# Queries and keys transposed as one tile, their halves and one-hots put in place by DMA

## The chip, the cores and the metric

The kernel runs on one core of a Trainium2 chip. The metric is device time in microseconds (us), median of three runs. A core has five engines that work side by side and wait for each other through semaphores: TensorE (PE; matrix products and transposes, into PSUM), ScalarE (ACT), VectorE (DVE), GpSimd (POOL) and SyncE (SP, which here only issues DMAs). PSUM has eight banks of 512 floats per partition. POOL does not read PSUM in this kernel.

## The reference

Attention within clusters, then two feed-forward stages. Only the first is changed.

```python
q_assign = np.argmax(np.einsum('bhsd,hcd->bhsc', q_n, c_n), axis=-1)   # q_n, c_n: normalised
k_assign = np.argmax(np.einsum('bhsd,hcd->bhsc', k_n, c_n), axis=-1)
mask = q_assign[:, :, :, None] == k_assign[:, :, None, :]
scores = scale * np.matmul(q, k.transpose(0, 1, 3, 2))
scores = np.where(mask, scores, -1000000000.0)
attn = softmax(scores)                       # written out in the reference
attn_out = np.matmul(attn, v)
# then: a mixture of experts (8 experts, the best one per token), and a dense feed-forward of width 2048
```

There are 2 x 8 = 16 heads, 768 tokens, 64 numbers per head and token, 16 clusters.

## The kernel before, in words

All products run on numbers split in two: a high half (rounded to the fast 32-bit type, fp32r) and a low half (the rest), with the products high x high, high x low and low x high added up. A head has 6 tiles of 128 tokens (QT), handled in two groups of 3 (HALF); a group of 3 tiles is 384 columns and fills a PSUM bank.

For a head, the operands of the scores stand in `qk_t`, transposed (64 numbers of the head down the partitions, tokens along the columns), in four blocks of 6 tiles, for each of two buffers u:

- A1: query high in rows 0 to 63, query low in rows 64 to 127; B1: key high in both. One product A1 x B1 gives both products with key high.
- A2: query high in rows 0 to 63 and 16 rows of one-hots; B2: key low and 16 rows of one-hots. The product A2 x B2 gives query high x key low, and the mask (a large negative number where the clusters differ).

How they are made before: POOL splits q and k of a head into `halves`, high and low side by side (`split_operands`, L416 and L418). TensorE transposes these 12 tiles in four batches of 3 into PSUM bank 7 (`operands`, L1157), and ScalarE copies each batch into A1 (scaled by 1/8) or B1 (`copy_operand`, L578). POOL copies query high to A2 (`copy_queries`, L444). After the cluster scores, SyncE moves key low from B1 to B2 and then key high to the lower rows of B1 (`move_keys`, L333 and L335). The cluster scores are 8 products (L1170); ScalarE copies them out (L592), TensorE transposes them (`cluster_rows`, L1177), VectorE and POOL find for each token the best cluster in four steps (L824, L829, L449 on POOL and L835, L839), TensorE transposes the one-hots into bank 7 (`onehots`, L1185), and ScalarE copies them in four pieces of 16 rows into A2 and B2, each with its scale and bias (`copy_onehot`, L586).

The order is written out by hand: each engine has its own program, and `attend(h)` is a head's pass on it, in six slots s. In slot s TensorE transposes two of 12 blocks of probabilities (L1215), computes a tile of scores (head h for s < 2, head h + 1 from s = 2 on; L1201, L1202), and multiplies the probabilities of the slot before with the values (L1231, L1229); ScalarE copies the high half of the transposed probabilities (L623) and does one exponential (L597); VectorE subtracts for the low half (L898) and takes one row maximum (L850). In between, `attend(h)` prepares operands, clusters and one-hots: those of head h + 2, and the one-hot transposes and copies of head h + 1. The finished output of three blocks is multiplied back to token order in slots 1 and 4 (`outputs_back`, L1243) and normalised by VectorE (L876).

The transposes of slot 0 need the first three exponentials of the head, those of slot 3 the other three. Bank 7 is shared in turn by operand batches, cluster scores and one-hots. `scores(h + 1, 0)` in slot 2 is the first instruction that needs the operands and one-hots of head h + 1. Value products of head h need POOL's split of the values (`split_values`, L426 and L428), which waits for the last value product of head h - 2, since it writes the same buffer; SyncE's load of the values of a later head (L311) waits for that split.

SyncE also loads q and k (L307, L308), and in some heads a 1 MB piece of the first expert's weights (L327) or, for h = 12 in its loop, writes finished outputs (L345). Its DMAs are issued strictly in the order of its program.

## Time and profile before

| | us |
|---|---|
| median of 3 runs | 861.78 (860.75 to 864.77) |
| the profiled execution's own time | 861.11 |
| its span in the trace | 859.0 |
| start of the first probability transposes | 30.21 |
| from head to head in the attention | 18.39 |

The profile is one execution. A row of a timeline gives start and length in us; instructions of TensorE are pipelined, so that the start of the next row, not the length, says what one costs. PEld is the load of TensorE's stationary operand, which runs beside it. An idle time in brackets stands before the row and names what ended it.

### The profile page before, as it was taken

How to read it: one execution, taken by the hardware profiler on the slowest of the kernel's cores; microseconds unless marked ns; L12 is line 12 of the kernel's file. 1: busy time of each engine (PE TensorE's matmuls, PEld its weight loads, DVE VectorE, ACT ScalarE, POOL GpSimd, SP SyncE). 2: the span in 40 equal slices, each digit the busy share in tenths (PEclk: the TensorE clock that was granted, in tenths of full speed). 3: DMA queues.
4: the chain of work that ended last, by engine and by line, in shares of the span. 5: the costliest groups of instructions: out<-in, count | busy, mean ns of one | idle time of the engine just before them, and what ended most of it. 6: DMA issues, size and time to landing. Idle time of an engine off the chain costs nothing.

```text
span 859.0 us, 13727 instructions
## 1 busy us (share of the span) xinstructions
PE 807.1 (94%) x4343; PEld 678.5 (79%) x4344; DVE 434.4 (51%) x766; ACT 397.3 (46%) x787; POOL 350.6 (41%) x390
## 2 busy tenths in 40 slices
PE   4999999999999974999999999999999999999995
PEld 3788888888888863788888888877888888888883
DVE  4677777777777786321222122224445444554442
ACT  3778888878888854422322232212223222232222
POOL 6345646355553105668965865866000100010001
PEclk9899999999999996999999999999999999999998
DMA  4323533312420208679977958865000100010001
GB/s 101 100 96 105 172 104 95 95 46 56 146 55 19 74 21 309 213 232 342 337 276 227 341 214 282 305 200 192 2 0 1 50 1 0 1 50 1 0 1 49
DMA packets 45427, 105.42 MB, mean 123 GB/s; under 512 B 5200, under 2 KB 12880, under 8 KB 44368
## 3 DMA queue, kind: packets, MB, share of 16 engines
q1 hardware_dynamic: 29584, 60.92, 21.9%
q0 software_dynamic: 15808, 44.04, 15.5%
q8 instruction: 20, 0.33, 0.2%
q14 instruction: 15, 0.12, 0.0%
HBM read 92.37 MB, written 6.29 MB: 115 GB/s over the span
## 4 chain that ended last, share of the span: by engine, by line
PE 82%; ACT 8%; issue 4%; DVE 3%; DMA 0%; POOL 0%; ACTq 0%; DVEq 0%; POOLq 0%
PE ps L1456 15%; PE ps L1443 15%; PE ps L1382 12%; PE ps L1402 12%; PE ps L1215 6%; PE ps L1170 3%; PE ps L1201 3%; PE ps L1231 3%; PE ps L1202 3%; PE ps L1229 3%; ACT qk_t L586 2%; PE ps L1157 2%; ACT prob L597 2%; PE ps L1392 2%; ACT p_t L623 2%
## 5 line engine op out<-in xcount | busy, mean ns | idle before, releaser
L391 POOL TENSOR_TENSOR weights<-raw_w,weights 128x2048 fp32r<-128x2048 f32 x34 | 157.2, 4626 | 53.2 <-DMA weights<-in_moe_w 36.9
L1456 PE MATMUL ps<-weights,g_t 128*128 128x512 f32 x576 | 141.2, 395 | 2.5 <-DVE g_t L1129 2.5
L1443 PE MATMUL ps<-y_t,weights 128*128 128x512 f32 x576 | 139.4, 392 | 0.0
L1456 PEld LDWEIGHTS ps<-weights,g_t 128*128 128x128 f32 x576 | 107.5, 188 | 27.1 <-DVE g_t L1129 4.2
L1443 PEld LDWEIGHTS ps<-y_t,weights 128*128 128x128 f32 x576 | 108.2, 188 | 23.7
L898 DVE TENSOR_TENSOR p_t<-ps,p_t 128x384 fp32r<-128x384 f32 x192 | 99.1, 552 | 53.7 <-ACT p_t L623 51.3
L1382 PE MATMUL ps<-weights,x_t 128*128 x456 | 111.4, 401 | 2.8 <-DVE x_t L1062 1.7
L1402 PE MATMUL ps<-weights,h_t 128*128 x456 | 109.6, 396 | 1.7 <-issue 1.7
L559 POOL DMA_INDIRECT out<-y_sb,order_u x12 | 11.7, 978 | 241.5 <-ACT y_sb L769 239.7
L1382 PEld LDWEIGHTS ps<-weights,x_t 128*128 128x128 f32 x456 | 85.8, 192 | 21.2 <-issue 3.5
L753 ACT ACTIVATE ps<-g_a,half 128x512 f32<-128x512 f32 x48 | 33.2, 692 | 149.7 <-DVE g_b L1124 149.7
L1402 PEld LDWEIGHTS ps<-weights,h_t 128*128 128x128 f32 x456 | 84.4, 188 | 19.4 <-issue 1.9
L850 DVE TENSOR_REDUCE nmax<-ps 128x1 f32<-128x768 f32 x96 | 91.2, 950 | 7.5 <-PE ps L1202 6.0
L623 ACT ACTIVATE p_t<-ps 128x384 fp32r<-128x384 f32 x192 | 83.5, 488 | 21.1 <-PE ps L1215 20.4
L597 ACT ACTIVATE prob<-ps,nmax 128x768 f32<-128x768 f32 x96 | 87.0, 906 | 1.8 <-DVE nmax L850 1.4
L1215 PE MATMUL ps<-ident,prob 128*128 128x128 f32 x576 | 79.9, 275 | 2.9 <-ACT prob L597 1.1
L1201 PE MATMUL ps<-qk_t 128*128 128x384 f32 x192 | 74.2, 387 | 2.9 <-ACT qk_t L586 2.1
L1215 PEld LDWEIGHTS ps<-ident,prob 128*128 128x128 f32 x576 | 65.9, 141 | 10.7 <-DVE p_t L898 5.2
L1231 PE MATMUL ps<-p_t,v_s 128*128 128x384 f32 x192 | 66.6, 347 | 0.7 <-DVE x_sb L876 0.6
L1202 PE MATMUL ps<-qk_t 80*128 80x384 f32 x192 | 66.0, 344 | 0.0
L708 ACT ACTIVATE h_t<-ps 128x1024 fp32r<-128x1024 f32 x19 | 19.5, 1026 | 91.5 <-PE ps L1392 91.5
L1123 DVE TENSOR_SCALAR g_a<-ps 128x512 f32<-128x512 f32 x48 | 33.1, 690 | 49.6 <-PE ps L1443 49.5
(177 smaller groups left out, 1078.5 us busy)
## 6 DMA issues: line engine op xcount, KB each, us to landing
raw_w<-in_moe_w SPq DMA_DIRECT2D x32, 1024.0 KB, 5.9
weights<-in_moe_w POOLq DMA_DIRECT2D x28, 1024.0 KB, 9.2
qk_t<-qk_t SPq DMA_DIRECT2D x32, 192.0 KB, 2.6
raw_w<-in_moe_w_in SPq DMA_DIRECT2D x4, 1024.0 KB, 6.5
weights<-in_moe_w_in POOLq DMA_DIRECT2D x4, 1024.0 KB, 8.6
raw_w<-in_moe_w_out SPq DMA_DIRECT2D x4, 1024.0 KB, 8.6
weights<-in_moe_w_out POOLq DMA_DIRECT2D x4, 1024.0 KB, 12.1
raw<-in_q SPq DMA_DIRECT2D x16, 192.0 KB, 2.9
```

The costliest lines, as they stand in the source:

```text
L391: pool.tensor_tensor(weights[:, unit % 2, 1, c * CHUNK:(c + 1) * CHUNK], low_chunk(unit, c), high_chunk(unit, c).bitcast(F32), ALU.subtrac ...
L597: act.activation(prob[:, c, :].rearrange("p (a n) -> p a n", a=2), s_ps[c % 2], ACT.Exp, bias=nmax[:, c % 2:c % 2 + 1], accum_out=sums[:, ...
L623: act.activation(p_t[:, s % 2, 0, t], pt_ps[:, t], ACT.Copy).then_inc(pth_done, 1)
L898: dve.tensor_tensor(p_t[:, s % 2, 1, t], pt_ps[:, t], p_t[:, s % 2, 0, t].bitcast(F32), ALU.subtract).then_inc(ptl_done, 1)
L1201: mm(o, qk_t[:, u, A1 + c, :], b1, start=True, stop=False)
L1202: last = mm(o, qk_t[0:D + NC, u, A2 + c, :], b2, start=False, stop=True)
L1215: last = tr(ps[:, 4 + t, c * P:(c + 1) * P], prob[:, HALF * g + c, k:k + P], ident[:])
L1231: last = mm(ot_ps, v_s[:, u, k, :], p_t[:, s % 2, 0, t, :], start=(k == 0), stop=(k == QT - 1))
L1382: last = mm(ps[:, n, :], x_t[:, u, a, k, :], flat[:, bass.ds(base + (b * UNIT + w), BANK)], start=(k == 0 and j == 0), stop=(k == KC - 1 a ...
L1402: last = mm(ps[:, 5 + u, :], h_t[:, a, n, :], flat[:, bass.ds(base + (b * UNIT + w), DM)], start=(n == 0 and j == 0), stop=(n == FC - 1 an ...
L1443: last = mm(ps[:, 4 + n % 2, :], wi[:, a, k, f * P:(f + 1) * P], y_ts[g % 2][:, b, k, :], start=(k == 0 and j == 0), stop=(k == KC - 1 and ...
L1456: last = mm(ps[:, t, :], g_t[:, n % 2, a, t * P:(t + 1) * P], wo[:, b, f, :], start=(f == 0 and j == 0), stop=(f == FC2 - 1 and j == 2))
```

## The change

- q and k are loaded side by side, a tile being 128 tokens x (64 of q, 64 of k), and TensorE transposes the unsplit tile: 6 transposes per head in two batches, in slots 2 and 3. q then lies in rows 0 to 63 of PSUM, k in rows 64 to 127.
- ScalarE copies the high halves of both into B1 (`high_halves`; the scale is a column of 1/8 and 1), VectorE subtracts them from PSUM into B2, the low halves (`low_halves`). POOL no longer splits q and k.
- POOL copies query high to A1 and A2 in one instruction. SyncE moves query low from B2 to A1, key high within B1, key low within B2 (`spread_halves`: three DMAs).
- The cluster scores are three products per group of tiles instead of four, and move from slot 5 to slot 4, with the cluster rows and the first two steps of the cluster search.
- The one-hots are transposed in slot 0 instead of slot 1. ScalarE copies all 128 rows in one instruction into `oh_sb`, scale and bias being columns, and SyncE puts their rows in place with four DMAs of 16 x 384 (`move_onehots`); `scores(h + 1, 0)` waits for these. The first head's are still copied by ScalarE.
- In slot 0 the value products stand ahead of the scores.

```diff
-                    sp.wait_ge(halves_done, 2 * (h - 1))
-                sp.dma_start(raw[:, u, 0:QT, :], q_h[bass.ds(h, 1)].squeeze(0)).then_inc(qk_in[u], 16)
-                sp.dma_start(raw[:, u, QT:, :], k_h[bass.ds(h, 1)].squeeze(0)).then_inc(qk_in[u], 16)
+                    sp.wait_ge(tr_done, 2 * (h - 1))
+                sp.dma_start(raw[:, u, :, 0:D], q_h[bass.ds(h, 1)].squeeze(0)).then_inc(qk_in[u], 16)
+                sp.dma_start(raw[:, u, :, D:], k_h[bass.ds(h, 1)].squeeze(0)).then_inc(qk_in[u], 16)
...
-            def move_keys(h):
+            def spread_halves(h):
                 u = h % 2
+                low = qk_t[:, u, B2:B2 + QT, :].bitcast(F32)
+                high = qk_t[:, u, B1:B1 + QT, :].bitcast(F32)
+                sp.wait_ge(low_done, 2 * (h + 1))
+                sp.dma_start(qk_t[D:, u, A1:A1 + QT, :].bitcast(F32), low[0:D]).then_inc(q_low, 16)
                 sp.wait_ge(ct_done, h + 1)
-                sp.dma_start(qk_t[0:D, u, B2:B2 + QT, :].bitcast(F32), qk_t[D:, u, B1:B1 + QT, :].bitcast(F32)).then_inc(keys_low, 16)
-                sp.wait_ge(keys_low, 16 * (h + 1))
-                sp.dma_start(qk_t[D:, u, B1:B1 + QT, :].bitcast(F32), qk_t[0:D, u, B1:B1 + QT, :].bitcast(F32)).then_inc(keys_high, 16)
-            move_keys(0)
+                sp.wait_ge(b2_done, h + 1)
+                sp.dma_start(high[0:D], high[D:]).then_inc(k_high, 16)
+                sp.wait_ge(q_low, 16 * (h + 1))
+                sp.dma_start(low[0:D], low[D:]).then_inc(k_low, 16)
+            def move_onehots(h):
+                u = h % 2
+                sp.wait_ge(oh_done, h + 1)
+                sp.wait_ge(k_low, 16 * (h + 1))
+                for t, row in ((A2, 0), (B2, 32), (A2 + HALF, 64), (B2 + HALF, 96)):
+                    sp.dma_start(qk_t[D:D + NC, u, t:t + HALF, :].bitcast(F32),
+                                 oh_sb[row:row + NC].rearrange("p (t n) -> p t n", n=P).bitcast(F32)).then_inc(oh_in, 16)
...
-                move_keys(h - 1)
+                if h >= 3:
+                    move_onehots(h - 2)
+                spread_halves(h - 1)
...
-            def split_operands(h, j, i, u, first):
...
             def copy_queries(h, u):
-                pool.wait_ge(opa_done, 4 * h + 2)
-                pool.tensor_copy(qk_t[0:D, u, A2:A2 + QT, :], qk_t[0:D, u, A1:A1 + QT, :]).then_inc(b2_done, 1)
+                pool.wait_ge(high_done, 2 * (h + 1))
+                pool.tensor_copy(qk_t[0:D, u, A1:A1 + 2 * QT, :].rearrange("p (a t) n -> p a t n", a=2),
+                                 qk_t[0:D, u, B1:B1 + QT, :].unsqueeze(1).broadcast_to([D, 2, QT, P]))\
+                    .then_inc(b2_done, 1)
...
-            def copy_operand(h, b, u, first, bank=7):
+            def high_halves(h, b, u, first, bank=7):
+                if not first and b == 0:
+                    act.wait_ge(s_done, QT * (h - 1))
+                act.wait_ge(tr_done, 2 * h + b + 1)
+                t = B1 + HALF * b
                 act.activation(qk_t[:, u, t:t + HALF, :].rearrange("p t n -> p (t n)"), x_bank[bank], ACT.Copy,
-                               scale=QSCALE if b < 2 else 1.0).then_inc(opa_done, 1)
-            def copy_onehot(h, j, u):
+                               scale=qscale[:, 0:1]).then_inc(high_done, 1)
+            def copy_onehot(h, first):
                 act.wait_ge(oh_tr, h + 1)
...
+                if not first:
+                    act.wait_ge(oh_in, 64 * (h - 1))
+                act.activation(oh_sb[:], x_ps, ACT.Identity, scale=mask_ab[:, 0:1], bias=mask_ab[:, 1:2]).then_inc(oh_done, 1)
...
                     if s in (2, 3) and ahead >= 2:
-                        copy_operand(h + 2, BATCH_OF[s], u, False)
-                    if s == 5 and ahead >= 2:
+                        high_halves(h + 2, s - 2, u, False)
+                    if s == 4 and ahead >= 2:
                         copy_cluster_scores(h + 2)
-                    if s == 1 and ahead >= 1:
-                        copy_onehot(h + 1, 0, un)
...
-                    if s in (0, 4) and ahead >= 2:
-                        copy_operand(h + 2, BATCH_OF[s], u, False)
-                    if s == 1 and ahead >= 1:
-                        copy_onehot(h + 1, 1, un)
+                    if s == 0 and ahead >= 1:
+                        copy_onehot(h + 1, first)
+                    if s == 0 and not first:
+                        copy_outputs(2 * h - 1, n, False)
                     if s < HALF:
                         expo(h, HALF + s, u)
                     elif ahead >= 1:
                         expo(h + 1, s - HALF, un)
-                    if s == 0 and not first:
-                        copy_outputs(2 * h - 1, n, False)
                     if s == 3:
                         copy_outputs(2 * h, n, first)
...
+            def low_halves(h, b, u, bank=7):
+                dve.wait_ge(high_done, 2 * h + b + 1)
+                hi, lo = (qk_t[:, u, t + HALF * b:t + HALF * (b + 1), :].rearrange("p t n -> p (t n)") for t in (B1, B2))
+                dve.scalar_tensor_tensor(out=lo, in0=x_bank[bank], scalar=qscale[:, 0:1], in1=hi.bitcast(F32),
+                                         op0=ALU.mult, op1=ALU.subtract).then_inc(low_done, 1)
...
+                    if s in (2, 3) and ahead >= 2:
+                        low_halves(h + 2, s - 2, u)
                     for t in range(2):
                         dve.wait_ge(pth_done, 2 * (QT * h + s) + t + 1)
                         dve.tensor_tensor(p_t[:, s % 2, 1, t], pt_ps[:, t], p_t[:, s % 2, 0, t].bitcast(F32),
                                           ALU.subtract).then_inc(ptl_done, 1)
-                        if s == 5 and ahead >= 2:
+                        if s == 4 and ahead >= 2:
                             (highest_score, best_clusters)[t](h + 2)
+                    if s == 5 and ahead >= 2:
+                        highest_label(h + 2)
+                        one_hot(h + 2)
                     if s == 3:
                         reciprocals(h, u)
                     if s < 2:
                         rowmax(h, 4 + s)
                     elif ahead >= 1:
                         rowmax(h + 1, s - 2)
-                    if s == 5 and ahead >= 2:
-                        highest_label(h + 2)
-                        one_hot(h + 2)
...
-            def operands(h, b, free, tiles=range(HALF), bank=7):
+            def operands(h, b, i, u, free, bank=7):
+                if b == 0:
+                    pe.wait_ge(qk_in[u], 32 * (i + 1))
                 if free:
                     pe.wait_ge(*free)
...
+                for n in range(HALF):
+                    last = tr(x_bank[bank][:, n * P:(n + 1) * P],
+                              raw[:, u, HALF * b + n, :], ident[:])
+                last.then_inc(tr_done, 1)
             def cluster_scores(h, u):
-                pe.wait_ge(opa_done, 4 * h + 4)
+                pe.wait_ge(low_done, 2 * (h + 1))
                 pe.wait_ge(cst_done, h + 1)
                 for a in range(2):
                     cols = slice(2 * NC * (1 - a), 2 * NC * (1 - a) + 4 * NC)
-                    for j, (rows, t) in enumerate(((P, A1), (D + NC, A1), (P, B1), (D + NC, B1))):
-                        tiles = qk_t[0:rows, u, t + a * HALF:t + (a + 1) * HALF, :].rearrange("p t n -> p (t n)")
-                        last = mm(ct_ps, cst[0:rows, u, j, cols], tiles, start=(a == 0 and j == 0),
-                                  stop=(a == 1 and j == 3))
+                    for j, (part, t) in enumerate(((0, B1), (1, B1), (0, B2))):
+                        tiles = qk_t[:, u, t + a * HALF:t + (a + 1) * HALF, :].rearrange("p t n -> p (t n)")
+                        last = mm(ct_ps, cst[:, u, part, cols], tiles, start=(a == 0 and j == 0),
+                                  stop=(a == 1 and j == 2))
                 last.then_inc(ct_done, 1)
...
-            def scores(h, c, u, first):
+            def scores(h, c, u, first, begin=False):
                 if c == 0:
-                    pe.wait_ge(oh_done, 2 * (h + 1))
+                    if begin:
+                        pe.wait_ge(oh_done, 1)
+                    else:
+                        pe.wait_ge(oh_in, 64 * h)
                     pe.wait_ge(b2_done, h + 1)
-                    pe.wait_ge(keys_high, 16 * (h + 1))
+                    pe.wait_ge(q_low, 16 * (h + 1))
+                    pe.wait_ge(k_low, 16 * (h + 1))
+                    pe.wait_ge(k_high, 16 * (h + 1))
                     pe.wait_ge(exp_done, QT * h + c - 1)
...
-            def attend(h, u, first, ahead):
+            def attend(h, i, u, first, ahead):
                 un = 1 - u
                 for s in range(QT):
                     if s in (2, 3) and ahead >= 2:
-                        operands(h + 2, BATCH_OF[s], {2: (oh_done, 2 * h + 4),
-                                                      3: (opa_done, 4 * h + 10)}[s])
-                    if s == 1 and ahead >= 1:
-                        onehots(h + 1, (opa_done, 4 * h + 9) if ahead >= 2 else None)
-                    if s == 5 and ahead >= 2:
+                        operands(h + 2, s - 2, i + 1, u, {2: (oh_done, h + 2), 3: (low_done, 2 * h + 5)}[s])
+                    if s == 4 and ahead >= 2:
                         cluster_scores(h + 2, u)
                     transpose_probs(h, s, first)
-                    if s == 5 and ahead >= 2:
+                    if s == 4 and ahead >= 2:
                         cluster_rows(h + 2)
-                    if s == 0 and ahead >= 2:
-                        operands(h + 2, 0, (cl_done, CL_PH * (h + 1) + 2))
+                    if s == 0 and ahead >= 1:
+                        onehots(h + 1)
                     if s == 1 and not first:
                         outputs_back(2 * h - 1, h - 1, un)
                     if s == 4:
-                        if ahead >= 2:
-                            operands(h + 2, 3, (opa_done, 4 * h + 11), (0,))
                         outputs_back(2 * h, h, u, first)
-                        if ahead >= 2:
-                            operands(h + 2, 3, None, (1, 2))
+                    if s == 0 and not first:
+                        prob_values(h - 1, QT - 1, un, False)
                     if s < 2:
                         scores(h, 4 + s, u, first)
                     elif ahead >= 1:
                         scores(h + 1, s - 2, un, False)
                     if s > 0:
                         prob_values(h, s - 1, u, first)
-                    elif not first:
-                        prob_values(h - 1, QT - 1, un, False)
```

Left out are the start (heads 0 and 1 in the same manner), the constants and the places of tiles.

The order on TensorE, slot 0 of head 2 or any later one, before (`halves` are the split operands, `onehot` the one-hots by token):

```order
L1157 MATMUL ps<-ident,halves 128x128 [waits cl_done,halves_done]
L1157 MATMUL ps<-ident,halves 128x128 x2
L1201 MATMUL ps<-qk_t 128x384 [waits exp_done]
L1202 MATMUL ps<-qk_t 128x384
L1201 MATMUL ps<-qk_t 128x384
L1202 MATMUL ps<-qk_t 128x384
L1231 MATMUL ps<-p_t,v_s 128x384 [waits ptl_done]
L1229 MATMUL ps<-p_t,v_s 64x384
L1229 MATMUL ps<-p_t,v_s 64x384 [waits ptl_done]
L1231 MATMUL ps<-p_t,v_s 128x384
L1185 MATMUL ps<-ident,onehot 128x128 [waits opa_done,cl_done]
L1185 MATMUL ps<-ident,onehot 128x128 x2
```

The same place in the changed kernel, from the probability transposes to the scores of slot 0:

```order
L1241 MATMUL ps<-ident,prob 128x128 [waits ptl_done]
L1241 MATMUL ps<-ident,prob 128x128 x2
L1206 MATMUL ps<-ident,onehot 128x128 [waits cl_done]
L1206 MATMUL ps<-ident,onehot 128x128 x2
L1257 MATMUL ps<-p_t,v_s 128x384 [waits ptl_done]
L1255 MATMUL ps<-p_t,v_s 64x384
L1255 MATMUL ps<-p_t,v_s 64x384 [waits ptl_done]
L1257 MATMUL ps<-p_t,v_s 128x384
L1227 MATMUL ps<-qk_t 128x384 [waits exp_done]
L1228 MATMUL ps<-qk_t 128x384
L1227 MATMUL ps<-qk_t 128x384
L1228 MATMUL ps<-qk_t 128x384
```

The one-hot transposes have moved from slot 1 to right behind the probability transposes of slot 0, the operand batch has left the slot, and the value products (of `p_t` and `v_s`) stand ahead of the scores.

SyncE before, one turn of its loop (`raw`, `v_sb` are loads; `qk_t<-qk_t` the two key moves):

```order
L307 DMA raw<-in_q 128x384 [waits halves_done]
L308 DMA raw<-in_k 128x384
L311 DMA v_sb<-in_v 128x384 [waits vs_done]
L333 DMA qk_t<-qk_t 64x768 [waits ct_done]
L335 DMA qk_t<-qk_t 64x768 [waits keys_low]
```

SyncE in the changed kernel, the same turn:

```order
L309 DMA raw<-in_q 128x6x64 [waits tr_done]
L310 DMA raw<-in_k 128x6x64
L313 DMA v_sb<-in_v 128x384 [waits vs_done]
L350 DMA qk_t<-oh_sb 16x384 [waits k_low,oh_done]
L350 DMA qk_t<-oh_sb 16x384 x3
L337 DMA qk_t<-qk_t 64x768 [waits low_done]
L340 DMA qk_t<-qk_t 64x768 [waits b2_done,ct_done]
L342 DMA qk_t<-qk_t 64x768 [waits q_low]
```

The one-hot moves stand right behind the value load, which waits for POOL's split of the values; the moves of operand halves are three.

VectorE in slot 4 before (rows named ISA and REGISTER_ALU set registers; `normal` is the normalised output, `nmax` the row maximum):

```order
L876 TENSOR_TENSOR normal<-ps,rsum 128x240 [waits spread_done]
L897 ISA
L898 TENSOR_TENSOR p_t<-ps,p_t 128x384 [waits pth_done]
L897 REGISTER_ALU
L898 TENSOR_TENSOR p_t<-ps,p_t 128x384 [waits pth_done]
L849 REGISTER_ALU
L850 TENSOR_REDUCE nmax<-ps 128x1 [waits s_done]
```

VectorE in the changed kernel, from the normalisation of slot 4 on:

```order
L893 TENSOR_TENSOR normal<-ps,rsum 128x240 [waits spread_done]
L916 ISA
L917 TENSOR_TENSOR p_t<-ps,p_t 128x384 [waits pth_done]
L840 REGISTER_ALU
L841 TENSOR_REDUCE cmax<-ps 128x12 [waits cs_done]
L916 REGISTER_ALU
L917 TENSOR_TENSOR p_t<-ps,p_t 128x384 [waits pth_done]
L845 ISA
L846 TENSOR_TENSOR ceq<-ps,cmax 128x192 [waits cl_done]
L866 REGISTER_ALU
L867 TENSOR_REDUCE nmax<-ps 128x1 [waits s_done]
```

The first two steps of the cluster search (`cmax`, `ceq`) have moved from slot 5 into slot 4, between the subtractions behind the normalisation and ahead of that slot's row maximum.

## Rows read from the trace of the kernel before

**Rows 1.** The page: its head.
```profile
span 859.0 us, 13727 instructions
```

**Rows 2.** SyncE's timeline (start us, us, instruction, count): key moves and a value load.
```profile
63.97 0.47 SPq L333 DMA_DIRECT2D qk_t<-qk_t  x1
...
107.39 0.33 SPq L311 DMA_DIRECT2D v_sb<-in_v  x1
...
284.65 0.46 SPq L333 DMA_DIRECT2D qk_t<-qk_t  x1
```

**Rows 3.** Timeline of the start, all engines.
```profile
4.09 1.42 SPq L317 DMA_DIRECT2D gates<-in_moe_w_gate  x2
...
29.18 0.88 ACT L597 ACTIVATE prob<-ps,nmax 128x768 f32<-128x768 f32 x1
...
30.21 0.87 PE L1215 MATMUL ps<-ident,prob 128*128 128x128 f32 x6 [0.33 <-ACT prob L597]
```

**Rows 4.** Busy us by engine in 100:300; at the end clock, DMA share, GB/s.
```profile
100.00:300.00 200.00, 195.11 (x1325) 172.62 (x1324) 148.67 (x287) 166.97 (x381) 91.24 (x186) 1.00 0.28 80
```

**Rows 5.** TensorE's timeline, one head from its slot 0 on; last, head 14.
```profile
103.11 0.82 PE L1215 MATMUL ps<-ident,prob 128*128 128x128 f32 x6
103.76 0.49 PE L1157 MATMUL ps<-ident,halves 128*128 128x128 f32 x3
...
104.79 0.34 PE L1231 MATMUL ps<-p_t,v_s 128*128 128x384 f32 x1
...
105.49 0.49 PE L1185 MATMUL ps<-ident,onehot 128*128 128x128 f32 x3
...
106.47 0.79 PE L1243 MATMUL ps<-back_w,o_t 128*128 128x80 f32 x6
...
109.20 0.55 PE L1157 MATMUL ps<-ident,halves 128*128 128x128 f32 x3 [0.30 <-ACT qk_t L586]
...
117.53 1.57 PE L1170 MATMUL ps<-qk_t,cst 128*64 128x384 f32 x8
118.94 0.82 PE L1215 MATMUL ps<-ident,prob 128*128 128x128 f32 x6
119.67 0.55 PE L1177 MATMUL ps<-ident,ct_sb 128*128 128x128 f32 x3
...
293.79 0.42 PE L1201 MATMUL ps<-qk_t 128*128 128x384 f32 x1 [0.82 <-ACT prob L597]
```

**Rows 6.** Groups of instructions, 60 to 290 us: busy us, mean ns, idle before.
```profile
L578 ACT ACTIVATE qk_t<-ps 128x384 fp32r<-128x384 f32 x49 | 24.0, 490 | 6.4 <-PE ps L1157 5.7
L586 ACT ACTIVATE qk_t<-ps 16x384 fp32r<-16x384 f32 x49 | 23.5, 480 | 0.9
```

**Rows 7.** POOL's timeline in the same head: the split of the values.
```profile
105.78 0.51 POOL L426 CAST v_s<-v_sb 128x384 fp32r<-128x384 f32 x1 [1.35 <-PE ps L1231]
106.37 0.99 POOL L428 TENSOR_TENSOR v_s<-v_sb,v_s 128x384 fp32r<-128x384 f32 x1
```

**Rows 8.** DMA issues of the whole run: KB each, median us to landing.
```profile
qk_t<-qk_t SPq DMA_DIRECT2D x32, 192.0 KB, 2.6
...
raw<-in_k SPq DMA_DIRECT2D x16, 192.0 KB, 3.7
...
x_rows<-x_sb SPq DMA_DIRECT2D x1, 1536.0 KB, 7.2
...
cen<-in_centroids SPq DMA_DIRECT2D x1, 32.0 KB, 1.9
gates<-in_moe_w_gate SPq DMA_DIRECT2D x2, 16.0 KB, 3.2
```

**Rows 9.** VectorE's timeline in the head of rows 5.
```profile
107.30 0.41 DVE L876 TENSOR_TENSOR normal<-ps,rsum 128x240 f32<-128x240 f32 x1 [0.44 <-PE ps L1243]
...
120.03 0.56 DVE L898 TENSOR_TENSOR p_t<-ps,p_t 128x384 fp32r<-128x384 f32 x1 [1.64 <-ACT p_t L623]
...
121.50 0.95 DVE L850 TENSOR_REDUCE nmax<-ps 128x1 f32<-128x768 f32 x1
```

More of the change, by code:

```diff
@@ L66 @@
 OHW = P
[L67 to L68 removed]
+FIRST_BANKS = ((4, 5), (6, 4))
 SPREAD = 2 * (BH - 2)
@@ L166, in build @@
     gates = place("gates", [P, H, 2 * E], F32, small)
-    slot_at = [small[0]]
     glog_h = place("glog_h", [P, QT, B, H, 2 * E], F32, small)
@@ L190, in build @@
     assert moe[0] <= nc.sbuf_usable_end
+    slot_at = [late + (2 * DM + 2 * KC * P) * 4]
+    r_slot = place("r_slot", [P, NT, P], BF16, slot_at)
     kept = [max(moe[0], small[0])]
@@ L784, in _ @@
             dve.memset(qk_t[D:D + NC, :, A2:A2 + QT, :].bitcast(F32), 0.0)
+            dve.memset(qscale[0:D], QSCALE)
+            dve.memset(qscale[D:], 1.0)
+            for a in range(4):
+                dve.memset(mask_ab[32 * a:32 * a + 32, 0:1], -MASKED if a % 2 else -1.0)
+                dve.memset(mask_ab[32 * a:32 * a + 32, 1:2], 0.0 if a % 2 else 1.0)
             dve.memset(half[:], 0.5).then_inc(const_dve, 1)
@@ L919, in attend @@
                         sum_logits(range(HALF), 1)
+            for b in range(2):
+                low_halves(0, b, 0, FIRST_BANKS[0][b])
             clusters(0)
+            for b in range(2):
+                low_halves(1, b, 1, FIRST_BANKS[1][b])
             for c in range(3):
```

124 lines of the change are left out of this document (49 added, 75 removed).

## The prediction

> **What bounds the kernel now.** I read the page first (span 859.0 us, 861.1 us for the profiled execution [rows 1]), then the busy time by stretches, then the timeline of one head engine by engine. SyncE's key move after the cluster scores comes once per head: 63.97 us in one head, 284.65 us twelve heads later, so 18.39 us per head [rows 2]; sixteen heads from 30.21 us on [rows 3] end near 320 us. Behind that the change moves only where one small tile lies, so the head period decides. In that stage TensorE is busy 195 of 200 us, ScalarE 167, VectorE 149, at full clock [rows 4]: TensorE is the bound, with small holes. I call a head's pass `attend(h)`, its six steps slots 0 to 5, and t the time since its first transpose of slot 0 (103.11 us in the head shown).
>
> Prices on TensorE [rows 5]: six 128-column instructions from 103.11 to 103.76, 0.108 us each ("short"); four 384-column ones from 104.79 to 105.49, eight from 117.53 to 118.94, 0.176 us each ("long"). A head has 60 short (36 probability transposes, 12 of operands, 3 and 3 of cluster rows and one-hots, 6 projections) and 56 long (24 scores, 24 values, 8 cluster scores): 6.5 + 9.9 = 16.3 us. The other 2 us are changes of kind and waits, the largest where the operand transposes of slot 2 wait 0.30 us (109.20) for the one-hot copies that ScalarE makes as four small instructions [rows 5].
>
> **Removed.** Six short and two long per head: 6 x 0.108 + 2 x 0.176 = 1.0 us on the bound. On ScalarE, two copies of 128 x 384 and three of the four one-hot copies, some 2.4 us at 0.48 to 0.49 us [rows 6], off the path except for the wait at 109.20. On POOL, two casts and two subtractions (0.5 and 1.0 us each, like the value split in rows 7), which hid beside TensorE, so nothing. Without a new wait a head would be 16.7 us (6.1 + 10.6, both worked out below), 1.7 less.
>
> **Added.** VectorE gets two subtractions of 128 x 384 out of PSUM. No row shows scalar_tensor_tensor on such operands; the nearest is the plain subtraction at about 0.5 us, and I bound one by 0.4 and 0.7. In slots 2 and 3 they stand behind a wait for the one-hots (below) and cost nothing; 149 + 11 of 200 us leaves VectorE room. If that cover goes, two of them are 1.0 us of VectorE on a head of 16.7, and a part of it, up to 0.4, would show. POOL's query copy doubles to 1.7 us, hidden before the cluster scores. SyncE gets the query-low move (hidden: 2.6 us [rows 8], wanted a head later) and four one-hot moves per head. These are the price of the change, since `scores(h+1, 0)` in slot 2 waits for them, and TensorE stands in order: behind it wait the value products of that slot and all of slot 3.
>
> **When the one-hots land.** TensorE in the new slot 0: six transposes, three one-hot transposes (t = 0.97), then the value products of the previous head's last step, now ahead of the scores. POOL's value cast starts 0.99 us after the start of those products (104.79 to 105.78), so t = 1.96; cast and subtraction and the hop to SyncE take 105.78 to 107.39, so the v load is issued at 3.57 [rows 2, 5, 7]. On SyncE the one-hot moves stand behind this v load and its wait for the value split; their own source is ready by about 2.0, so it is the v wait that releases them. The v issue takes 0.33; the first move starts at 3.94. One issue takes 0.47 for a 64-row move, 0.71 for the 512-piece gate loads [rows 2, 3]; below, 0.37 (the v issue with its gap). I take 0.50 pitch: the fourth starts at 5.44. Landing: 2.6 us for 192 KB on the chip, 1.9 for 32 KB from HBM, 3.2 for the gate loads [rows 8]; these are 24 KB, so I take the 32 KB row with a little, 2.0: all four are in at 7.45, and TensorE goes on at t = 7.55. Bounds: 5.05 + 1.9 + 0.1 = 7.05, and 3.94 + 3 x 0.71 + 3.2 = 9.3.
>
> The Trainium skill, "DMA: Bandwidth & Descriptors", section "Anatomy of one DMA — SWDGE (gpsimd) path", says that a transfer costs about 2.0 us whatever its size, plus bytes over 436 GB/s. It speaks against cutting one copy into four transfers of 24 KB, and is given for the other issuing path. By it the fourth would land at 5.44 + 2.06 = 7.50 and the head be 0.05 us longer. The rows agree roughly: 1.9 us at 32 KB, 2.6 at 192 KB.
>
> When would `scores(h+1, 0)` run without this wait? Before it stand 30 short and 16 long: 3.2 + 2.8 = 6.1. So TensorE stands for 7.55 - 6.1 = 1.45 us in each head. Everything else of slots 0 to 2 is done by then.
>
> **From there to the next head.** From that instant: 16 long and 9 short to the cluster scores, 3.8; six long, 1.05 (4.85); the cluster rows wait for ScalarE's copy and begin 0.73 after the cluster scores end (118.94 to 119.67), 5.6; three rows, 5.9; the projections start, and VectorE's normalisation begins 0.83 later (106.47 to 107.30), 6.75; it takes 0.41. Slot 4 on VectorE now also holds highest score and best cluster: the piece from subtraction to row maximum is 120.03 to 121.50, 1.47, so 8.6; the row maximum 0.95 (9.55); from the start of the exponential to the transposes that wait for it 1.03 (29.18 to 30.21): 10.6 [rows 3, 5, 9]. TensorE's own work ends at about 10.1 to 10.2, so this chain through VectorE takes the end, by 0.4. A head is 7.55 + 10.6 = 18.15 us, against 18.39: 0.24 less. TensorE's saved 1.0 us and the lost waits are nearly all spent at the new wait.
>
> **Sum.** Heads 1 to 12: 12 x 0.24 = 2.9 less. Head 13: no v load stands before the one-hot moves any more, they start at 2.0 and land by 5.6, before 6.1; period 16.7, 1.7 less. Head 14: its exponential behind the one-hot copies made TensorE wait 0.82 (293.79) [rows 5]; that goes with the copies, 1.0 less. Start and head 0: six short fewer in front and two copies fewer between the first exponentials could bring 1.5 us by slot 0 (30.21), but head 0 has its own one-hot wait, behind POOL's weight load; I take 0.6 less, between 0 and 1.6. The 1.5 MB store in head 9 (7.2 us to landing [rows 8]) is issued some 3 us before slot 0 and stands ahead of v and one-hots: 0.9 more. Together 5.3 less, on 861.1: 855.8, which lies 0.69% under the median of 861.8. I round the small terms towards no gain and say 856.4.
>
> **Rivals.**
> - *The moves are hidden* (22%). The one-hots land near 6.5 (issues at 0.37, landings shorter than any row, or TensorE later than I count): a head is 16.8 to 17.3, so 12 x 1.1 to 1.6 = 13 to 19 less, and with the other terms (2.4 less) 840 to 846. For it: ScalarE and POOL are relieved of far more than VectorE is burdened with. Against it: no landing under 1.9 us in the trace.
> - *Even* (13%). The landing is as forecast, but slots 4 and 5 are longer than counted: VectorE has normalisation, two cluster steps and the row maximum in one slot, then label and one-hot ahead of the next row maximum, and the one-hot transposes now stand in slot 0, ahead of the value products, 0.1 us after their source by my count. 0.2 to 0.5 more per head: 858 to 863.
> - *Slower* (17%). The moves land late: 0.71 per issue and 3.0 to 3.2 to landing, as the gate loads did, t = 9.1 to 9.3. A head is 19.7 to 19.9, 12 x 1.3 to 1.5 = 16 to 18 more, less the 2.4: 874 to 877. It decides from a landing after t = 7.8 on; at 8.4 it is 12 x 0.6 = 7 more, 866. For it: the moves share a queue with v and, in heads with a 1 MB weight chunk, with a backlog. Against it: the on-chip key moves land in 2.5 to 2.6 always.
>
> The Trainium skill, same page, section "Specifications", gives 512 B as the least piece at line rate. The q and k loads now have 256 B pieces. The trace has no such load; the 1536 B ones land in 3.7 us [rows 8]. It would make the backlog in the weight-chunk heads longer, by the rule, and is a part of why I give the slow case 17%.
>
> **Chances and range.** The forecast itself has 48%, with its own range 851 to 860 (landing 7.2 to 7.8). What can be told from no change is about 0.5%: under 857.5 is faster, over 866.1 slower. The forecast's share is 29 points faster, 19 within; hidden is faster, even is within, slower is slower: 51%, 32%, 17%. The range takes in most of the hidden and half of the slow case: 842 to 869.
>
> **What would show it.** In the profile after: TensorE idle before the first score product of slot 2, 1.0 to 1.9 us in each of heads 1 to 12, put down to a DMA, and none in heads 13 and 14; key moves 18.15 us apart; the v issue near t = 3.6 with four issues right behind it; the next head's transposes released by an exponential, not by TensorE's own work. I am wrong if the period is under 17.5 or over 18.7, if that idle time is missing, or if another wait (one-hot transposes for VectorE, transposes for subtractions) is larger than it.

## The result: slower by 1.9%

The changed kernel took 877.25 us (median of 4 runs, 872.49 to 881.99), the kernel before, beside it, 862.46 us (4 runs, 860.75 to 864.77): ratio 1.019, 95% interval [1.015, 1.022]. Forecast were 856.4 us and 842 to 869. The profiled execution took 872.49 us, 11.4 more than that of before; it is the shortest of the four, so the median holds 4.8 us more than what is explained here.

The page of after, and busy us by engine in 100:300 (the columns are those of [rows 4]):

```profile
span 870.7 us, 13419 instructions
```
```profile
100.00:300.00 200.00, 181.84 (x1192) 159.21 (x1191) 151.36 (x295) 137.54 (x313) 65.91 (x117) 0.98 0.35 89
```

TensorE was busy for 195 of 200 us and is now for 182; ScalarE went from 167 to 138, POOL from 91 to 66. Less work, in more time: the engines wait.

TensorE's timeline in the head that starts at 87.94 (t = 0), against [rows 5], then the same place a head later:

```profile
87.94 0.87 PE L1241 MATMUL ps<-ident,prob 128*128 128x128 f32 x6 [0.28 <-ACT prob L604]
...
88.90 0.42 PE L1257 MATMUL ps<-p_t,v_s 128*128 128x384 f32 x1
...
93.63 0.82 PE L1241 MATMUL ps<-ident,prob 128*128 128x128 f32 x6
96.15 0.44 PE L1227 MATMUL ps<-qk_t 128*128 128x384 f32 x1 [1.70 <-ACT prob L604]
...
100.04 1.20 PE L1193 MATMUL ps<-qk_t,cst 128*64 128x384 f32 x6
...
101.81 0.55 PE L1200 MATMUL ps<-ident,ct_sb 128*128 128x128 f32 x3
102.20 0.79 PE L1269 MATMUL ps<-back_w,o_t 128*128 128x80 f32 x6
...
107.01 0.87 PE L1241 MATMUL ps<-ident,prob 128*128 128x128 f32 x6 [0.28 <-ACT prob L604]
...
115.56 0.44 PE L1227 MATMUL ps<-qk_t 128*128 128x384 f32 x1 [2.02 <-DMA qk_t<-oh_sb]
...
116.53 0.83 PE L1255 MATMUL ps<-p_t,v_s 128*64 128x384 f32 x2
```

A head is 107.01 - 87.94 = 19.07 us. The one large hole stands ahead of slot 2's first score product, 1.70 us. The row puts it down to an exponential (ten of the twelve times in heads 1 to 12); a head later the same wait has the moves' name. Which is right is what the experiments ask first. The kernel's text already speaks against the exponential: this product waits for the one of slot 1, and the one that ends just before 96.15 is slot 2's:

```profile
91.96 0.92 ACT L604 ACTIVATE prob<-ps,nmax 128x768 f32<-128x768 f32 x1
...
95.05 0.91 ACT L604 ACTIVATE prob<-ps,nmax 128x768 f32<-128x768 f32 x1
```

SyncE and POOL in the same head (against [rows 2, 7]):

```profile
91.59 0.33 SPq L313 DMA_DIRECT2D v_sb<-in_v  x1
92.02 2.48 SPq L350 DMA_DIRECT2D qk_t<-oh_sb  x4
```
```profile
89.97 0.51 POOL L434 CAST v_s<-v_sb 128x384 fp32r<-128x384 f32 x1 [2.41 <-PE ps L1257]
90.57 0.99 POOL L436 TENSOR_TENSOR v_s<-v_sb,v_s 128x384 fp32r<-128x384 f32 x1
```

The v load goes out at t = 3.65 and the moves from 4.08 on, 0.63 us from start to start, so the fourth starts at 5.97. It lands 1.92 us later, at 7.89 (1.9 is the median of all 60), and TensorE goes on 0.32 us behind that, at t = 8.21. The wait for the moves is the first of six that stand ahead of this product. In heads 2 to 12, which are passes of a loop, it is 0.32 to 0.33 us from the landing to the product; in heads 0 and 1, which are written out, 0.04 to 0.05. That the later waits cost this time in the loop is likely, but no run isolates it. DMA issues of the whole run (against [rows 8]):

```profile
raw<-in_k SPq DMA_DIRECT2D x16, 192.0 KB, 3.6
...
qk_t<-oh_sb SPq DMA_DIRECT2D x60, 24.0 KB, 1.9
```

VectorE at the end of that head (against [rows 9]):

```profile
103.12 0.41 DVE L893 TENSOR_TENSOR normal<-ps,rsum 128x240 f32<-128x240 f32 x1 [1.40 <-PE ps L1269]
103.45 0.55 DVE L917 TENSOR_TENSOR p_t<-ps,p_t 128x384 fp32r<-128x384 f32 x1
...
104.91 0.95 DVE L867 TENSOR_REDUCE nmax<-ps 128x1 f32<-128x768 f32 x1
```

Head 0 is worse. TensorE's timeline of the start, and POOL's weight load:

```profile
29.15 0.87 PE L1241 MATMUL ps<-ident,prob 128*128 128x128 f32 x6 [0.32 <-ACT prob L604]
...
31.27 0.55 PE L1206 MATMUL ps<-ident,onehot 128*128 128x128 f32 x3 [1.25 <-DVE onehot L856]
...
39.52 0.45 PE L1227 MATMUL ps<-qk_t 128*128 128x384 f32 x1 [3.40 <-DMA qk_t<-oh_sb]
```
```profile
30.23 0.92 POOL L402 DMA_DIRECT2D weights<-in_moe_w  x1
```

**The sum, from both traces.** Head periods are taken from the exponential that releases slot 0 to the same one a head later (28.12 for head 0 after, 29.18 before).

| | before | after | difference |
|---|---|---|---|
| start, to slot 0 of head 0 | 30.21 | 29.15 | -1.1 |
| head 0 | 17.68 | 21.07 | +3.4 |
| heads 1 to 12 together | 220.5 | 231.7 | +11.1 |
| head 13 | 18.39 | 17.37 | -1.0 |
| head 14 | 15.97 | 14.99 | -1.0 |

That is 11.4 more. Of the 12 heads head 1 took 18.59, nine 19.01 to 19.07, and two, heads 4 and 10, 21.02 and 20.65: there TensorE's granted clock is 0.5 (1.2 GHz) for 3.4 us, from 116.5 and from 232.6 us. The first falls 1.0 us after the resumption at 115.56: the pair of half-width products at 116.53 takes 0.83 us where it takes 0.50 to 0.52 elsewhere. The stretch 110:120 (granted clock last but two):

```profile
110.00:120.00 10.00, 7.98 (x45) 7.17 (x44) 6.35 (x11) 5.70 (x14) 4.74 (x7) 0.83 0.11 30
```

Before, the attention from 26.2 to 323.2 us was all at full clock. So these two heads cost (21.02 - 19.05) + (20.65 - 19.05) = 3.6 us of the 11.1, 0.3 of it the longer hole in head 4 (2.02 against 1.70) and the rest most likely the clock.

### The profile page after: what moved, and what is told of

The parts are those of the page before. It is cut to its first block, busy times and chain, and to the rows that moved or that the text cites. A ratio compares the mean times of both kernels' runs of the same rounds, so it can differ in the third digit from the quotient of the medians.

```text
span 870.7 us, 13419 instructions
## 1 busy us (share of the span) xinstructions
PE 796.0 (91%) x4215; PEld 666.6 (77%) x4216; DVE 449.1 (52%) x810; ACT 365.4 (42%) x710; POOL 308.7 (35%) x278
## 4 chain that ended last, share of the span: by engine, by line
PE 81%; DVE 6%; issue 5%; ACT 4%; DMA 1%; POOL 1%; SPq 1%; DVEq 0%; ACTq 0%; POOLq 0%
PE ps L1472 15%; PE ps L1459 15%; PE ps L1398 12%; PE ps L1418 12%; PE ps L1241 5%; PE ps L1227 3%; PE ps L1257 3%; PE ps L1228 3%; PE ps L1255 3%; PE ps L1269 2%; PE ps L1193 2%; PE ps L1408 2%; ACT prob L604 2%; DVE nmax L867 1%; PE ps L1180 1%
## 5 line engine op out<-in xcount | busy, mean ns | idle before, releaser
L1472 PEld LDWEIGHTS ps<-weights,g_t 128*128 128x128 f32 x576 | 107.3, 188 | 27.3 <-DVE g_t L1152 4.2
L1459 PEld LDWEIGHTS ps<-y_t,weights 128*128 128x128 f32 x576 | 108.1, 188 | 23.8
L1398 PEld LDWEIGHTS ps<-weights,x_t 128*128 128x128 f32 x456 | 85.7, 191 | 21.4 <-issue 3.5
L1241 PE MATMUL ps<-ident,prob 128*128 128x128 f32 x576 | 81.9, 279 | 5.4 <-ACT prob L604 4.9
L1257 PE MATMUL ps<-p_t,v_s 128*128 128x384 f32 x192 | 69.4, 362 | 0.7 <-DVE x_sb L893 0.6
L1227 PEld LDWEIGHTS ps<-qk_t 128*128 128x128 f32 x192 | 37.9, 197 | 30.8 <-ACT prob L604 22.9
```

The source lines that it names most:

```text
L1227: mm(o, qk_t[:, u, A1 + c, :], b1, start=True, stop=False)
L1241: last = tr(ps[:, 4 + t, c * P:(c + 1) * P], prob[:, HALF * g + c, k:k + P], ident[:])
L1257: last = mm(ot_ps, v_s[:, u, k, :], p_t[:, s % 2, 0, t, :], start=(k == 0), stop=(k == QT - 1))
L1398: last = mm(ps[:, n, :], x_t[:, u, a, k, :], flat[:, bass.ds(base + (b * UNIT + w), BANK)], start=(k == 0 and j == 0), stop=(k == KC - 1 a ...
L1459: last = mm(ps[:, 4 + n % 2, :], wi[:, a, k, f * P:(f + 1) * P], y_ts[g % 2][:, b, k, :], start=(k == 0 and j == 0), stop=(k == KC - 1 and ...
L1472: last = mm(ps[:, t, :], g_t[:, n % 2, a, t * P:(t + 1) * P], wo[:, b, f, :], start=(f == 0 and j == 0), stop=(f == FC2 - 1 and j == 2))
```

## Experiments

Theory M: the fourth one-hot move lands last and releases TensorE. Rival V: a chain through VectorE or ScalarE ends last, as the releaser's name says. Rival C: the clock.

**Moves ahead of the v load.** In SyncE's program `move_onehots` goes in front of the wait for the value split:

```diff
                 sp.dma_start(raw[:, u, :, D:], k_h[bass.ds(h, 1)].squeeze(0)).then_inc(qk_in[u], 16)
+                if h >= 3:
+                    move_onehots(h - 2)
                 if h >= 2:
                     sp.wait_ge(vs_done, h - 1)
...
                 load_head(h, h % 2)
-                if h >= 3:
-                    move_onehots(h - 2)
```

> SyncE issues the four one-hot moves of a head before the v load instead of behind it; nothing else differs. Theory M (the four moves end last): the moves are then released by ScalarE's copy at t = 2.1 instead of by POOL's value split at 3.65; four issues at 0.62 us and 1.9 to land end at 6.0, before TensorE gets to the first scores of slot 2 (t = 6.3), so a head takes 6.3 + 10.9 = 17.15 us instead of 19.05 and the time is 12 x 1.9 = 23 us less than the change's 877, about 854. Theory V (the longer chain of VectorE in slots 2 to 5 sets the period, and the wait only reflects it; the profile names an exponential at it): no change, 19.05 per head, 877. Theory C (the lower clock in the attention costs the time): the time moves by no more than the 3 us that two dips cost.

Measured: 848.49 us (4 runs), ratio to before 0.984 [0.981, 0.988]. SyncE and TensorE in the head that starts at 136.76:

```profile
138.88 2.49 SPq L352 DMA_DIRECT2D qk_t<-oh_sb  x4
141.41 0.58 SPq L315 DMA_DIRECT2D v_sb<-in_v  x1
```
```profile
154.12 0.87 PE L1241 MATMUL ps<-ident,prob 128*128 128x128 f32 x6 [0.27 <-ACT prob L604]
...
160.39 0.42 PE L1227 MATMUL ps<-qk_t 128*128 128x384 f32 x1
...
171.45 0.76 PE L1241 MATMUL ps<-ident,prob 128*128 128x128 f32 x5 [0.27 <-ACT prob L604]
```

The issues come at t = 2.12 and the hole is gone; heads 2 to 13 take 17.35 us, 1.70 less than after, where the holes are 1.60 to 1.70 (2.02 in head 4). No engine's work changed, so V falls as the cause of the hole, and the exponential in its row was named wrongly. The clock never dips between 27.7 and 307.6 us, so C falls as the main cause too. The period is 0.2 more than expected, and yet the time is 5.5 us under the 854 expected, which was reckoned from a median of 877 with more in it than the waits. Between the two profiled executions it is 23.8 us less, 23.7 of it in heads 1 to 12: the 3.6 of heads 4 and 10 and 20 for the twelve waits. The moves are hidden with little in hand: in the head above the fourth lands 0.4 us ahead of the product, and by the loop's 0.32 us that leaves 0.1.

**Scores ahead of the values in slot 0 (that part undone).**

```diff
-                    if s == 0 and not first:
-                        prob_values(h - 1, QT - 1, un, False)
                     if s < 2:
                         scores(h, 4 + s, u, first)
                     elif ahead >= 1:
                         scores(h + 1, s - 2, un, False)
+                    if s == 0 and not first:
+                        prob_values(h - 1, QT - 1, un, False)
```

> Slot 0 of TensorE has the scores ahead of the value products again, the rest is the changed kernel. Theory M: the products end 0.70 us later, POOL's split, the v load and the moves follow, and a head takes 19.75 us: 12 x 0.7 = 8 more, 885. Theory V: no change, 877 or a little less, since the row maximum of slot 0 comes earlier.

Measured: 894.08 us, ratio to before 1.038 [1.033, 1.042]. Of the six heads in 1 to 12 without a dip of the clock four take 19.73 to 19.77, what four long products (4 x 0.176 = 0.70 us) in front of the values give on 19.05; head 1 takes 19.30 and head 3, with a hole of 2.65, 20.31. In the others the hole is 2.05 to 2.13, but for 1.84 and 2.58 (1.60 to 1.70 in the changed kernel). One of them:

```profile
80.29 0.44 PE L1227 MATMUL ps<-qk_t 128*128 128x384 f32 x1 [2.09 <-DMA qk_t<-oh_sb]
```

Five heads take 21.3 to 21.4 and one 23.2. Seven spells at clock 0.5 lie in the attention, of 3.4 us but for one of 6.8, where the changed kernel had two: longer holes came with more spells, at 1.6 us for one of 3.4. They are most of what the expectation of 885 lacked: 11.5 us in six of the heads 1 to 12, where the changed kernel lost 3.6. The new order of slot 0 is a gain in this kernel, since it lets the value split, the v load and the moves behind it go earlier.

**ScalarE copies the one-hots in four (the move by DMA undone).** SyncE's moves are left out, and TensorE's scores wait for `oh_done`; of the diff only ScalarE's part is shown.

```diff
...
-                act.activation(oh_sb[:], x_ps, ACT.Identity, scale=mask_ab[:, 0:1], bias=mask_ab[:, 1:2]).then_inc(oh_done, 1)
+                act.wait_ge(k_low, 16 * (h + 1))
+                for j in range(2):
+                    for t, row, scale, bias in ((A2, 64 * j, -1.0, 1.0), (B2, 64 * j + 32, -MASKED, 0.0)):
+                        t += j * HALF
+                        last = act.activation(qk_t[D:D + NC, u, t:t + HALF, :].rearrange("p t n -> p (t n)"),
+                                              x_ps[row:row + NC, :], ACT.Copy, scale=scale, bias=bias)
+                last.then_inc(oh_done, 1)
```

> The one-hots are copied to their place by ScalarE in four instructions of 16 rows, in slot 0 where the one copy stands, and SyncE has no one-hot moves; q and k still go through one transpose. Theory M: ScalarE is busy 1.4 us longer ahead of the exponential of slot 0, the last scores of the head wait for it by about 1 us, a head takes 17.3 to 18.2 us, and the time is 855 to 867. Theory V: near 877, since VectorE's chain is as long.

Measured: 864.23 us (10 runs), ratio 1.002 [0.999, 1.005]; heads 2 to 12 18.44 to 18.49. The hole is gone, and another has come, behind the four copies (1.96 us, where the one took 0.68) that stand ahead of the output copy on ScalarE:

```profile
86.51 1.96 ACT L593 ACTIVATE qk_t<-ps 16x384 fp32r<-16x384 f32 x4
88.50 0.49 ACT L613 ACTIVATE o_t<-ps 128x384 f32<-128x384 f32 x1
```
```profile
89.04 0.90 PE L1269 MATMUL ps<-back_w,o_t 128*128 128x80 f32 x6 [0.83 <-ACT o_t L613]
```

So the one copy is worth 1.1 us a head if its moves are hidden (18.45 against 17.35), and the rest of the change, with the four copies in their new place, makes no difference that could be measured.

**No moves.** SyncE's moves of heads 1 to 15 are left out, and TensorE waits for `oh_done` in their place (ScalarE's wait for the moves goes too); the mask is missing from the scores.

```diff
-                        pe.wait_ge(oh_in, 64 * h)
+                        pe.wait_ge(oh_done, h + 1)
```

> The one-hot moves of heads 1 to 15 are left out (so the mask is missing for them), scores wait for ScalarE's copy instead. Theory M: a head takes 6.3 + 10.9 = 17.15 us, 854 in all, the same as with the moves ahead of the v load if these are really hidden there. Theory V: 877. Theory C: 874 to 877.

Measured: heads 2 to 13 take 17.34 to 17.38, as with early moves, which therefore cost nothing there; head 0 takes 18.4, against 21.1 in both kernels with moves. The whole, 863.74 us (10 runs), says nothing: from slot 0 of the last head on it takes 574 us where before, after and the early moves take 556 to 557. Without the mask the attention's output is another and tokens can go to other experts; that this is the reason is not shown.

**Two more moves.** A dose of M on the changed kernel (the new tile, its semaphore and a wait for the moves of the head before are not shown):

```diff
+                for j in range(2):
+                    sp.dma_start(spare[D:D + NC, j], oh_sb[32 * j:32 * j + NC].bitcast(F32)).then_inc(spare_in, 16)
                 for t, row in ((A2, 0), (B2, 32), (A2 + HALF, 64), (B2 + HALF, 96)):
```

> Dose. The changed kernel, with two more moves of 24 KB issued by SyncE in every head ahead of the four one-hot moves; they copy 32 rows of oh_sb to a spare tile that nobody reads. Nothing else changes. Theory M (the fourth move's landing releases TensorE): each additional issue takes the pitch seen in the changed kernel, 0.62 us, so TensorE resumes 1.24 us later: 19.05 + 1.24 = 20.3 us a head in heads 1 to 12 where the clock stays up, head 0 about 1.2 later too, heads 13 and 14 still 17.4 and 15.0. 13 x 1.24 = 16 us over the changed kernel's 872.5 to 877, and with longer idle the clock dips come oftener, at 1.6 us each as when the scores stood first: 889 to 900. Rival V (a VectorE or ScalarE chain ends last, and the landing is near it): less than 0.4 us a head, 873 to 880.

Measured: 900.93 us, ratio 1.044 [1.041, 1.048], a little over the range of 889 to 900 given. SyncE in the head that starts at 116.72, and TensorE's hole in the head before it:

```profile
120.82 1.22 SPq L353 DMA_DIRECT2D spare<-oh_sb  x2
122.09 2.49 SPq L355 DMA_DIRECT2D qk_t<-oh_sb  x4
```
```profile
104.31 0.68 PE L1232 MATMUL ps<-qk_t 128*128 128x384 f32 x1 [2.97 <-DMA qk_t<-oh_sb]
```

Seven of the heads at full clock take 20.28 to 20.41 (head 1 19.86), that is 19.05 + 2 x 0.63 with a little: M at its price, a third time. Four heads are 1.5 to 2.8 longer, with spells of 3.4 and 6.8 us at clock 0.5. Expected wrongly: heads 13 and 14 took 18.25 and 15.97, 0.9 and 1.0 more. TensorE now waits for the moves there too, 0.87 and 1.02 us, so of the 1.25 added the moves of after had only 0.4 and 0.2 to spare.

**Slot 4's row maximum first, on top of the early moves.** This asks what sets 17.35.

```diff
-                        if s == 4 and ahead >= 2:
-                            (highest_score, best_clusters)[t](h + 2)
...
                         rowmax(h + 1, s - 2)
+                    if s == 4 and ahead >= 2:
+                        highest_score(h + 2)
+                        best_clusters(h + 2)
```

> Moves ahead of the v load, as in the run of 848.5 us, and on VectorE highest_score and best_clusters of slot 4 stand behind that slot's row maximum instead of beside its two subtractions. In the trace of that run (17.35 us a head) the row maximum of slot 4 starts 0.60 to 0.65 us later for them, its exponential is what the next head's transposes wait for, and TensorE's idle time there is 0.27 us. Theory R (that idle time is the row maximum's): the idle time goes and no more, as TensorE is then the bound: 17.1 us a head, 13 x 0.25 = 3.3 us, 845 to 846.5. Rival (the one-hots are late next, since ceq and the candidates come about 0.7 us later): no gain or a loss up to 0.4 us a head, 848 to 853. Rival (it was the ScalarE order): 17.35, 848.5.

Measured: 849.07 us (6 runs), ratio 0.983 [0.981, 0.986], no gain over 848.5. Heads 4 to 13 take 17.28 to 17.34 (-0.06). The profiled execution lost more than that in head 0, 22.49 against 21.10: at the end of the hole there (2.87 us) the clock falls to 0.5 for 3.4 us. VectorE, ScalarE, TensorE:

```profile
153.11 0.95 DVE L867 TENSOR_REDUCE nmax<-ps 128x1 f32<-128x768 f32 x1
```
```profile
153.72 0.87 ACT L628 ACTIVATE p_t<-ps 128x384 fp32r<-128x384 f32 x2 [1.59 <-PE ps L1242]
154.48 0.91 ACT L604 ACTIVATE prob<-ps,nmax 128x768 f32<-128x768 f32 x1
```
```profile
155.61 0.87 PE L1242 MATMUL ps<-ident,prob 128*128 128x128 f32 x6 [0.18 <-ACT prob L604]
```

The row maximum now ends at 154.06, and the exponential starts at 154.48 all the same, since ScalarE's two copies of slot 5's transposes end only then. Theory R falls: two chains, one through VectorE and one from TensorE through ScalarE, end within 0.2 us of each other, and taking one away bares the other.

**The first weight load later, on top of the early moves.** POOL issues it behind `copy_queries(2)`:

```diff
-            load_hi(0, 0)
             attend(0, 0, 0)
...
                     copy_queries(h + 2, u)
+                if h == 0:
+                    load_hi(0, 0)
```

> Moves ahead of the v load, as in the run of 848.5 us, and GpSimd issues its first 1 MB weight load behind copy_queries(2) in head 0, about 43.7 us into the span, instead of at 30.2. In head 0 of that run TensorE waited 3.4 us for the one-hots of head 1, with the 16 DMA engines at a share of 1.0 from 30 to 36 us. Theory L (the moves' packets stand behind the load's): head 0 goes from 21.1 to 18.4 us, the length that it had without moves, and nothing else moves: 845.8, 845 to 847, unless the load then delays head 1's moves (from 17.01), which are issued about 6 us behind it: then the gain shows in head 0 and is lost in head 1. Rival (the q, k and v loads of head 2 that SyncE issued ahead of the moves are what they stand behind): head 0 stays at 20.5 to 21.1, 848 to 849.

Measured: 846.85 us (5 runs), ratio 0.982 [0.979, 0.984]. POOL, then TensorE in heads 0 and 1:

```profile
41.15 0.92 POOL L402 DMA_DIRECT2D weights<-in_moe_w  x1
```
```profile
37.05 0.45 PE L1228 MATMUL ps<-qk_t 128*128 128x384 f32 x1 [0.23 <-DMA qk_t<-oh_sb]
...
54.71 0.44 PE L1228 MATMUL ps<-qk_t 128*128 128x384 f32 x1 [0.59 <-DMA qk_t<-oh_sb]
```

Head 0 goes from 21.1 to 18.57: the 1 MB load was what the moves stood behind, and the rival, the q and k loads, falls. Head 1 goes from 17.01 to 17.66, as feared, and 1.9 us stay in the heads; the medians, 1.6 us apart, do not tell the two kernels apart by themselves.

**All three edits.** The two diffs above, together.

> All three edits together: moves ahead of the v load, slot 4's row maximum ahead of the cluster steps, the first weight load behind copy_queries(2). If theories R and L hold and the gains add, 848.5 - 3.3 - 2.7 = 842.5, 841 to 844. If only one holds, 845 to 846.5. If neither, 848 to 853.

Measured: 846.34 us (5 runs), ratio to before 0.981 [0.978, 0.984]: the lowest median, but not to be told from the 846.85 without the row maximum's edit. That is what was expected if only one of the theories R and L held (845 to 846.5), and R had fallen. It beats both kernels.

## Why the prediction was wrong

The mechanism was right: a new wait ahead of slot 2's first score product in heads 1 to 12, none in heads 13 and 14, v issue at t = 3.57 forecast and 3.65 found, and more than the saved work spent on it. The prediction's own sign of being wrong, a period over 18.7, came true at 19.05. What failed is its size, and it decided the sign, since forecast and before were only 0.24 us a head apart.

- **"When the one-hots land" (failed).** Forecast t = 7.55, found 8.21. By parts: the first move starts at 4.08 instead of 3.94 (+0.14); the pitch is 0.63 and not 0.50, three times (+0.39); the fourth move lands 1.92 after its issue and not 2.0 (-0.08); from the landing to TensorE's next product it is 0.32 and not 0.1 (+0.22). The pitch was taken close to the rows of a 64-row move (0.47) and a v load (0.37); the 512-piece gate loads gave 0.71. It lay inside the bounds stated, near the end that was given too little weight. Over 12 heads 0.66 is 7.9 us, more than the whole gain of 5.3 that was forecast.
- **"From there to the next head" (0.26 short).** Forecast 10.6, found 107.01 - 96.15 = 10.86. The row maximum starts 8.76 after the resumption and not 8.6; from its end to the next transposes it takes 1.15 and not 1.03. 3 us over 12 heads. The two add up: 18.15 + 0.92 = 19.07.
- **The base of 16.7 was too low.** Without any wait a head takes 17.35 (early moves, no moves, head 13). TensorE reaches slot 2 at 6.27 and not at 6.1, and from there takes 11.06. This is why head 13 gave 1.0 and not 1.7, and it means that hidden moves alone could not have given the 16.8 to 17.3 of that rival.
- **Start and head 0 (-0.6 forecast, +2.3 found).** The start gained 1.1. Head 0's own one-hot wait was named, "behind POOL's weight load", but not priced: it is 3.40 us, and 2.7 us of head 0 are the moves' (21.1 against 18.4); the range given, 0 to 1.6 less, left it out. The other 0.7 of head 0's 3.4 stands in the kernel without moves too; its largest new wait is the 1.25 us for the one-hots at 31.27, and what it costs was not tested.
- **The clock (not forecast).** The rows of before show the attention at full clock; after has two spells at 0.5, and the two heads are 3.6 us longer together. In the six runs without the hole in heads 1 to 12 there is none from 28 to 305 us, but for one in the row maximum's run, at the end of head 0's hole. Both spells began about 1 us behind a hole (2.02 us in head 4, 1.66 in head 10), but ten more such heads, and head 0 with 3.40, had none behind theirs. What decides, these runs don't show.
- **Head 14**: 1.0 forecast, 1.0 found. **The 1.5 MB store**: 0.9 forecast. It goes out at 218.69, 4.5 us ahead of slot 0 of head 10; the hole in that head is 1.66 us as in the others, so it added nothing. The 1.6 us more of head 10 go with its dip of the clock.
- **Added instructions**: VectorE's scaled subtraction takes 0.62 (0.4 to 0.7 forecast) and hides, as does POOL's query copy at 1.46 (1.7 forecast); the q and k loads in 256 B pieces land in 3.5 and 3.6 us in the median, against 2.9 and 3.7 in pieces of 1536 B before, and TensorE waits for neither between 60 and 290 us. The Trainium skill, "DMA: Bandwidth & Descriptors", section "Specifications", gives 512 B as the least transfer at line rate; in this kernel shorter pieces cost no time that shows, and no run here tests the rate. The 2.06 us estimated for a move from that page's section "Anatomy of one DMA — SWDGE (gpsimd) path" stand against 1.9 measured. That estimate was not what failed: the pitch of the four issues and the time behind the landing were.

Together, for the profiled executions, 16.7 us between 5.3 less and 11.4 more: 7.9 for the landing, 3.1 for the chain to the next head and 3.6 for the two heads with the dips, less 0.5 for head 1, which was shorter than the rest (18.59); 2.9 for the start and head 0, 0.7 for head 13, and 0.9 less, as the store cost nothing.

The slow rival gave 874 to 877, and the median is 877.25. Its condition came true (TensorE goes on after t = 7.8, at 8.2), but its own sum for that was nearer 866, and its prices did not come true (0.71 per issue and 3.0 to 3.2 to landing, against 0.63 and 1.9); the rest is head 0, the longer chain, the clock and what the other three runs have more than the profiled one. That this rival met the median is luck.

The prediction missed another thing: it saw that the v load ahead of the moves is what releases them, and did not ask what the two in the other order would be worth. It is 1.7 us a head.

## What to carry to other kernels

When a copy leaves a compute engine for several small DMAs, count when the last one releases its reader: first issue + (issues - 1) x pitch + landing + the time from the landing to the reader's next instruction. Give each term its dear end once, as here three of the four went that way; where the forecast's margin is smaller than the spread of those prices, the sign is not known. Then look at what stands ahead of the issues in their queue: here a load that nobody needed for a head stood ahead of moves that were needed in 4 us, and swapping the two turned 1.9% slower into 1.6% faster. And where a wait goes, look for the second chain before working on the first.

## What the runs showed of the hardware

- Four DMAs of 16 rows and 24 KB go out 0.63 us apart from SyncE (2.48 for four), and each lands in 1.9; those of 192 KB on the chip take 0.46 to 0.60 to issue and land in 2.6. An eighth of the bytes was not cheaper to issue.
- The same v load took SyncE 0.33 us to issue ahead of the moves (after) and 0.58 right behind them (early moves).
- With a 1 MB load in flight the same move needed 5 us: in the run with early moves the fourth is issued at 34.4 and TensorE goes on at 39.52; with the load issued 11 us later it goes on at 37.05.
- TensorE's granted clock fell to 0.5 (1.2 GHz) in the middle of the busy stage in the kernels with a hole in every head: 2 spells in the attention (6.8 us in all) with holes of 1.6 to 1.7 us, 7 (27.3 us) with 2.1, 5 (23.9 us) with 2.9. In the six runs without the holes of heads 1 to 12 there was none, but for one at the end of head 0's hole in the row maximum's run. A head with one of 3.4 us is 1.6 us longer. More idle time did not always bring more of them.
- The changed kernel's four runs took 872.49 us (mean clock 0.975), 876.67 (0.975), 877.82 (0.969) and 881.99 (0.961): the two longest have the lowest clock, but the first two are 4.2 us apart at the same one, and why is not known.
- The releaser that a row names can be a later event of a semaphore that had long reached the count waited for: ten of twelve holes were put down to slot 2's exponential, while the product needed slot 1's, which had ended 3 us earlier, and all went when the moves came early.
